# A factor product cut into quarters of the array, and a second expert picked early, in an attention, FFN and expert kernel

## The diff under test

Three things. The product U.T x is computed in quarters: partitions 0 to 63 and 64 to 127 are contracted by separate 64-row, 64-column matmuls, even and odd t into different column halves and different banks; job "odd" does these and VectorE copies the odd bank to `z_odd`, then job "z" adds it to the even bank by two matmuls with halves of the identity. `u_pair` is half as wide and is no longer zeroed. Second, the second expert, with most tokens of the rest in the first half, is picked in block 4 and takes place 1 in the order of experts; its four pieces are loaded into places of their own and split during tiles 0 to 2. Third, the expert loop is guided by one table entry `TODO` per tile instead of `PREP`: split the up weights now, split the down weights after or ahead of the tile's work; the forced preparation at tile 2 is gone.

```diff
-                if kind == "z":
+                if kind == "odd":
+                    even = side_bank(None, n + 1)
+                    if n > 0:
+                        pe.wait_ge(side_out, n)
...
                     for t in range(T):
-                        mm = pe.matmul(dst[:, 0:DM], u_pair[:, t].rearrange("p a r -> p (a r)"), rows[:, b * T + t, :],
-                                       start=(t == 0), stop=(t == T - 1))
+                        for half, rr in enumerate(HALVES):
+                            to, at = (dst, HALVES[1 - half]) if t % 2 else (even, rr)
+                            zz = pe.matmul(to[at, 0:DM], u_pair[rr, t].rearrange("p a r -> p (a r)"),
+                                           rows[rr, b * T + t, :], start=(t < 2), stop=(t == T - 2))
+                        if t == T - 2:
+                            mm = zz
+                elif kind == "z":
+                    pe.wait_ge(side_out, jobs_before["odd", b, 0])
+                    for at, other in zip(HALVES, HALVES[::-1]):
+                        mm = pe.matmul(dst[at, 0:DM], ident[:, other], z_odd[:, :], start=False, stop=True)
...
+                if f in (6, 7) and (b + 1) * BLK % T == 0:
+                    jobs.append((("odd", "z")[f - 6], (b + 1) * BLK // T, 0))
...
+                 (4, 1): "count", (4, 2): "second",
+                 (4, 3): "order", (4, 7): "rank",
...
             for n in range(2 * EP):
-                if n >= 2:
-                    sp.wait_ge(ew_lo, n - 1)
-                load_piece(expert, n, PRE_AT[n % 2])
+                if n == 2 * EP - 1:
+                    sp.wait_ge(ew_lo, 1)
+                load_piece(expert, n, PRE_AT[n])
+            sp.wait_ge(ew_lo, 2)
+            load_piece(second, 1, 1)
             store_x2(NBLK - 1)
+            sp.wait_ge(ew_lo, 3)
+            load_piece(second, 2, 2)
+            sp.wait_ge(ew_lo, 4)
+            load_piece(second, 0, 0)
+            sp.wait_ge(x2_stored, 16 * NBLK)
+            sp.wait_ge(lastT_done, BLK)
+            load_piece(second, 3, 3)
...
             def step(i):
+                todo = table(act, TODO, i, 7)
+                with act.If((todo & DOWN_NOW) != 0):
+                    prepare(i - 1, 1)
                 tile_work(i)
-                prepare(i - 1, 1)
-                prepare(i, 0)
+                with act.If((todo & DOWN_LATER) != 0):
+                    prepare(i - 1, 1)
+                with act.If((todo & UP) != 0):
+                    prepare(i, 0)
...
             tile_work(0)
-            tile_work(1, False)
+            piece_hi(1, 1, 0)
+            piece_hi(1, 1, 1)
+            h_relu(1, 0)
+            hT(1, 0)
+            h_relu(1, 1)
+            piece_hi(1, 1, 2)
+            hT(1, 1)
             x_hi(2)
+            piece_hi(1, 1, 3)
             tile_work(2)
             act.wait_ge(tables_ready, 1)
-            act.wait_ge(r_pe, 10)
-            prepare(2, 0)
...
+            piece_lo(1, 1, 0)
             h_lo(1, 1)
...
-            prepare(2, 0)
+            piece_lo(1, 1, 1)
             weigh(2)
+            piece_lo(1, 1, 2)
+            piece_lo(1, 1, 3)
             expert_steps(dve, step)
```

## What the kernel has to compute

```python
# attention with features: q, k, v are (4, 8, 576, 64)
proj = x @ w_phi;  proj -= max(abs(proj));  phi = [exp(proj), exp(-proj)]
out = (phi(q) @ (phi(k).T @ v)) / (phi(q) @ sum(phi(k)) + 1e-6)
x = heads side by side                       # (4, 576, 512)
# token mixing of rank 32, then an FFN 512 -> 2048 -> 512
u = x + (x.T @ U @ V).T                      # U (576, 32), V (32, 576)
x = u + relu(u @ w_ch1) @ w_ch2
# experts: 8 of 512 -> 1024 -> 512; a token takes its argmax expert,
# or its predecessor's where sigmoid(x @ w_local) >= 0.5
e[s] = argmax(x[s] @ w_gate) if s == 0 or local[s] < 0.5 else e[s-1]
out[s] = softmax(x[s] @ w_gate)[e[s]] * relu(x[s] @ w1[e[s]]) @ w2[e[s]]
```

## Baseline

| what | value |
|---|---|
| median of 3 runs | 906.2 us (904.82 to 908.9) |
| profiled execution | 904.64 us, span 902.5 us |
| TensorE (PE) busy | 881.2 us, 98% |
| VectorE (DVE), ScalarE (ACT), GpSimd (POOL) busy | 326.0, 249.8, 147.1 us |
| chain that ended last: PE's share | 88% |
| granted TensorE clock, stretches of 30 us from 640 to 880 us | 1.00 of full |

### One profiled run, no edit

How to read it: one execution, slowest core, us unless ns; L and a number is a source line. 1 busy time by engine, 2 the same in 40 slices (tenths; PEclk the granted TensorE clock), 3 DMA queues, 4 the chain that set the end, 5 groups by cost and what they waited for, 6 DMA issues and landing times.

```text
span 902.5 us, 18821 instructions
## 1 busy us (share of the span) xinstructions
PE 881.2 (98%) x7070; PEld 765.5 (85%) x7071; DVE 326.0 (36%) x618; ACT 249.8 (28%) x497; POOL 147.1 (16%) x157
## 2 busy tenths in 40 slices
PE   8999999999999999999999999999998999999996
PEld 6999999789998999799898899988776878788875
DVE  4666676431222222113224233112655342342221
ACT  4566666521111111011111101101224332332221
POOL 0211122466000000000000000055131221121112
PEclk9899999999999999999999999999999999999999
DMA  6634442222000000000000001041136151311111
GB/s 135 155 104 122 120 123 78 62 70 71 1 36 1 1 36 1 1 1 36 1 0 36 1 1 48 1 145 46 43 122 239 54 219 35 122 59 35 41 36 41
DMA packets 41883, 55.83 MB, mean 62 GB/s; under 512 B 24944, under 2 KB 25072, under 8 KB 41840
## 3 DMA queue, kind: packets, MB, share of 16 engines
q1 hardware_dynamic: 38160, 44.36, 16.0%
q0 software_dynamic: 3360, 10.49, 3.6%
q10 hardware_dynamic: 320, 0.36, 0.2%
HBM read 45.76 MB, written 9.96 MB: 62 GB/s over the span
## 4 chain that ended last, share of the span: by engine, by line
PE 88%; DVE 3%; issue 2%; DMA 2%; SPq 2%; ACT 1%; ACTq 1%; POOLq 0%; DVEq 0%; POOL 0%
PE bank L1480 22%; PE bank L1482 21%; PE bank L1481 21%; PE bank L1398 7%; PE bank L1414 3%; PE bank L1371 3%; PE bank L1668 2%; PE bank L1527 2%; PE bank L1545 2%; PE bank L1382 1%; DMA rows<-in_moe_w 1%; PE bank L1359 1%; PE bank L1620 1%; ACT W L866 1%; PE bank L1559 1%
## 5 line engine op out<-in xcount | busy, mean ns | idle before, releaser
L993 DVE SCALAR_TENSOR_TENSOR hid_lo<-bank,hid_hi 128x384 fp32r<-128x384 f32 x96 | 53.5, 558 | 311.7 <-ACT hid_hi L841 311.7
L841 ACT ACTIVATE hid_hi<-bank 128x384 fp32r<-128x384 f32 x96 | 47.2, 492 | 363.0 <-PE bank L1482 363.0
L1482 PE MATMUL bank<-uT_hi,W 128*128 128x384 f32 x384 | 129.7, 338 | 0.0
L1480 PE MATMUL bank<-uT_hi,W 128*128 128x384 f32 x384 | 129.4, 337 | 0.3 <-DVE uT_lo L1010 0.3
L1481 PE MATMUL bank<-uT_lo,W 128*128 128x384 f32 x384 | 128.9, 336 | 0.0
L1480 PE MATMUL bank<-W,hid_hi 128*128 128x512 f32 x288 | 117.0, 406 | 0.0
L1482 PE MATMUL bank<-W,hid_lo 128*128 128x512 f32 x288 | 113.3, 393 | 0.0
L1481 PE MATMUL bank<-W,hid_hi 128*128 128x512 f32 x288 | 113.0, 392 | 0.0
L1480 PEld LDWEIGHTS bank<-uT_hi,W 128*128 128x128 f32 x384 | 72.1, 188 | 4.2 <-DVE uT_lo L1010 0.5
L1481 PEld LDWEIGHTS bank<-uT_lo,W 128*128 128x128 f32 x384 | 72.1, 188 | 3.7
L1398 PE MATMUL bank<-vv,kp 64*128 64x65 f32 x1152 | 74.4, 276 | 0.0
(11 more groups left out here) (236 smaller groups left out, 1276.7 us busy)
## 6 DMA issues: line engine op xcount, KB each, us to landing
rows<-in_moe_w SPq DMA_DIRECT2D x16, 1024.0 KB, 5.6
stage<-in_moe_w_ch SPq DMA_DIRECT2D x16, 512.0 KB, 4.1
qk_raw<-in_q SPq DMA_DIRECT2D x32, 144.0 KB, 2.9
vv<-in_v SPq DMA_DIRECT2D x32, 144.0 KB, 3.1
x_rows<-rows SPq DMA_DIRECT2D x6, 768.0 KB, 3.3
qk_raw<-in_k SPq DMA_DIRECT2D x30, 144.0 KB, 2.9
out<-stage,oid_now POOLq DMA_INDIRECT x20, 2.8
qk_raw<-in_k ACTq DMA_DIRECT2D x2, 144.0 KB, 4.5
```

The costliest lines, as they stand in the source:

```text
L841: act.activation(hid_hi[:, n % 2], bank[:, HB[n % 2], 0:TOK], ACT.Relu).then_inc(hid_hi_out, 1)
L993: dve.scalar_tensor_tensor(out=hid_lo[:, n % 2], in0=bank[:, HB[n % 2], 0:TOK], scalar=0.0, in1=hid_hi[:, n % 2].bitcast(F32), op0=ALU.max ...
L1480: pe.matmul(dst, lhs_hi, rhs_hi, start=start, stop=False)
L1482: return pe.matmul(dst, lhs_lo, rhs_hi, start=False, stop=stop)
```

## Measured

The edit saved 1.1% of the run time.

The first comparison gave 895.29 us for the changed kernel (893.15 to 897.09, four runs) against 906.63 us (904.82 to 908.9, four runs): ratio 0.9893, 95% interval 0.9847 to 0.994. A second one, further down, gave 896.6 us against 904.23 us, ratio 0.9928 (0.9898 to 0.9959). Each ratio comes with its interval from the record of that comparison and is not the quotient of the two medians (0.9875 and 0.9916).

A forecast was written before the change was run, and what follows sets the result against it. The prediction took TensorE's time and waits to bound the kernel: 906.2 us less 4.8 for the two factor products and 2.6 for the expert loop gives 898.8 us, range 893 to 904.

The forecast's parts named there:

- the limit named: Wherever the change acts, TensorE is busy for 98% of the span, so only its time or its waits count.
- The product in quarters: Both factor products, made as smaller products in quarters of the array, were to gain 4.8 us together.
- four small products side by side: In each factor product, 18 smaller products each fill a quarter of the array, and four run at once.
- the time for them, 3.9 us: In each factor product, 4.5 products of 0.86 us were to last 3.9 us, instead of 7.99 us in all before.
- The closing product with the identity: The closing pair of matmuls with the identity was to add 0.9 us to each factor product.
- The wait ahead of the second product: Behind the gate parts, job odd waits for earlier side jobs to be copied out: 0.8 us off the second product's gain.
- the 0.6 us given back for it: At the end of attention ScalarE has less cover: 0.6 us off the first product's gain.
- The second expert's weights: In the expert loop, loading and splitting these weights differently was to gain 2.6 us.
- 3.1 us from tile 3: Turn from tile 2 to 3, 16.36 us, where ScalarE stands behind a 9.08 us weight load: 3.1 us could go.
- 0.5 us from the next tile: The next tile's turn took 13.01 us against 12.51 undisturbed: 0.5 us could go.
- The 1 us given back for splits ahead of tile 3's hT_lo: Two splits on VectorE, some 4.5 us, still stand ahead of tile 3's hT_lo: 1 us off the expert gain.
- The picking chain under the FFN: The longer chain that picks experts sits under FFN chunks with slack; the sum had no cost for it.

The follow-up runs named there:

- A second one, further down: The changed kernel, unaltered, run again against the kernel before: 896.6 us against 904.23 us, ratio 0.9928 (0.9898 to 0.9959).

## Looking back

### Why the sum came out right and its terms did not

The forecast was 7.4 us less, 898.8 us, in a range of 893 to 904 us. Measured were 895.29 us and later 896.6 us, and 7.7 us less by the traces. The direction, the size of the whole and the limit named (TensorE's time and its waits) held. Two terms were wrong in opposite senses: the product was taken 1.6 us too high and the expert part 1.9 us too low. That these nearly cancel, so that the sum came within 0.3 us of the traces, is luck.

**The main cause.** 4.5 us of the 7.8 us come from the expert part, because ScalarE and VectorE no longer stand in order ahead of work that TensorE waits for. With only that order changed in the kernel before (the forced split of the second expert's weights a tile later, the table entries read at the start of a tile's work), the expert part fell from 260.61 to 256.07 us, and the changed kernel has 256.09. With the product put back and the expert part left, runs at full clock had a median of 897.1 us, against 901.1 us for the kernel before and 893.8 us for the changed one. The factor product gives 3.2 us, and 0.1 us was gained ahead of it.

**The product in quarters: predicted 4.8 us, measured 3.2 us.** The forecast put four small products side by side, one in each quarter of the array. That was right: 36 passes at the old pace of 0.43 us would be 15.5 us one after the other, and took 4.51 us. The Trainium skill, "TensorEngine Tiling (Array Packing)", section "Tiling Modes", has the array work as four independent tiles of 64 by 64. By that page the quarters overlap, and the trace agrees, with its 4.51 us. The step that failed is the time for them, 3.9 us, from 18 small products shared evenly as 4.5 to a quarter. Nine values of t don't split evenly, five even and four odd, and the quarters with the even ones set the end: five of 0.86 us are 4.3 us. The trace has it so: after eight steps of four passes come two steps of two. The closing product with the identity took 1.08 us where 0.9 was forecast. The forecast also slipped by 0.1 us in its own sum: 7.99 less 3.9 and 0.9 is 3.2 us for a product, not 3.1. The wait ahead of the second product was 0.94 us where 0.8 was forecast. At the end of attention no new wait for ScalarE appeared, so the 0.6 us given back for it were not lost there. About 0.4 us more is lost around each product, and the forecast had no term for it. At the first it lies in the attention matmuls around the closing product: 48 of them in one piece took 2.7 us before (179.03 to 181.71), and in two pieces, on either side of it, 3.05 us after (175.45 to 176.88 and 177.89 to 179.51). At the second no single row names it. The first product gave 2.0 us, the second 1.1 us, where 2.5 and 2.3 were forecast.

**The second expert's weights: predicted 2.6 us, measured 4.5 us.** The forecast took 3.1 us from tile 3 and 0.5 us from the next tile, and gave 1 us back. Three things:

- It was right that the turn from tile 2 to 3 lost 3 us because ScalarE stood behind a load just issued, and right that this loss would go (16.36 us became 13.32). It was wrong to take the early pick and load as what removes it. The weights were not needed before tile 5, where the first preparation of an ordinary change of expert falls. With the forced preparation merely moved one tile later in the kernel before, tile 2 to 3 took 13.22 us and the expert part gained 2.5 us; with the table entries also read at the start of a tile's work it took 256.07 us, against 256.09 us in the changed kernel and 260.61 us before. The early pick has no gain of its own here.
- The 1 us given back for splits ahead of tile 3's hT_lo was not lost. They fill VectorE from 675.06 us up to that hT_lo, which starts at 679.47 us, 0.35 us after ScalarE ends its hT_hi at 679.12 us, and TensorE shows no wait (timeline of VectorE, after):

```profile
677.26 2.28 DVE L1244 TENSOR_TENSOR W<-rows,W 128x2048 fp32r<-128x2048 f32 x1
679.47 0.68 DVE L1258 TENSOR_TENSOR hT_lo<-bank,hT_hi 128x512 fp32r<-128x512 f32 x1
```

- The later changes of expert were left out of the sum. Each cost some 0.6 us before (13.08 us instead of 12.5), since two table reads and branches stood between a tile's work and the split of the up weights. With those reads put back at the end of the step in the changed kernel, both turns became long again and the expert part grew by 1.47 us. The forecast's sum had nothing for these two turns, some 1.2 us together.

**The picking chain under the FFN** cost nothing, as forecast: it lies between the second product and the first turn of rows, and the changed kernel is 3.2 us ahead at the start of that stretch (380.38 against 377.16 us) and 3.3 us at its end (629.94 against 626.66 us).

**The median.** The first medians were 11.3 us apart. Some 4 us of that goes with the share of runs that had a stretch of reduced clock; at equal clock the kernels are 7.1 to 7.3 us apart. The forecast had no term for this.

### What to carry to other kernels

Where an in-order engine both feeds TensorE and prepares data for later, ask first when that data is needed: moving the preparation behind the arrival of its load, and reading the table entries ahead of the tile's work, brought here all that the early pick, the early loads and the new table together did in the expert part (256.07 against 256.09 us). When work is spread over four quarters of the array, the largest count of a quarter sets the time, not the mean (five products of 0.86 us, 4.51 us in all).

### What the runs showed of the hardware

In four of seven traces the granted clock fell to 0.50 of full, the level of 1.2 GHz, soon after 40 us. In all seven TensorE had just waited for a load of k. Timeline of the kernel before, and windows of its first loss (us; in order PE, PEld, DVE, ACT, POOL busy; clock; DMA share; GB/s):

```profile
39.63 0.40 PE L1359 MATMUL bank<-ident,qk_raw 64*128 64x64 f32 x6 [1.33 <-DMA qk_raw<-in_k]
```

```profile
38.00:42.00 4.00, 2.67 (x36) 2.56 (x36) 2.28 (x3) 0.49 (x1) 0.00 (x0) 0.78 0.75 190
42.00:44.00 2.00, 2.00 (x26) 2.00 (x25) 0.00 (x0) 0.87 (x2) 0.00 (x0) 0.50 0.43 118
```

The waits were 1.24 to 1.68 us in the traces with the loss and 0.97 to 1.31 us in those without, so the wait alone doesn't decide. The loss is worth 5.3 to 5.4 us in either kernel by the medians of the runs at either clock; two traces of the changed kernel, one with it and one without, have spans of 894.8 and 891.7 us, 3.1 us apart. That is of the size of the expert part's 4.5 us, and it was not expected. No run took the wait away, so that it is the cause is not shown.

Two smaller ones. A float32 matmul of 64 rows and 64 columns ran at the same pace per pass as one of the full array, 0.43 us from start to start, and four of them ran at once: what would be 15.5 us in a row took 4.51, the uneven split included. And reading a table entry from memory and branching on it costs an engine time that the profile calls "issue": 0.57 us ahead of the split where the entry had been read before, 1.66 us in the kernel before and 1.74 us in the changed kernel with two reads and branches put ahead of it again.
